# Moving the convolution of the next block from the last to the second step of an eight-step block

### What is the reference?

```python
def _attn_ref(x, weight):            # x [2, 4096, 192], weight [8 heads, 7 taps]
    w = softmax of weight over the taps          # written out with exp, sum + 1e-09
    x_pad = np.concatenate([np.zeros((B, pad, D), dtype=np.float32), x], axis=1)
    idx = np.arange(S)[:, None] + np.arange(K)[None, :]
    x_unf = x_pad[:, idx, :].reshape(B, S, K, H, group)
    return np.einsum('hk,bskhg->bshg', w, x_unf).reshape(B, S, D)

def _moe_ref(x, w_in, w_out):        # w_in [192, 2048], w_out [2048, 192]
    h = x @ w_in
    g = np.maximum(0.01 * h, h)
    return g @ w_out

def _moe2_ref(x, w_in, w_out, a, b):
    h = x @ w_in
    h2 = h * h
    h3 = h2 * h
    P = a[0] + a[1] * h + a[2] * h2 + a[3] * h3
    Q = 1.0 + np.abs(b[0]) * np.abs(h) + np.abs(b[1]) * h2
    return (P / (Q + 1e-06)) @ w_out

def reference(...):
    x = _attn_ref(x, weight).reshape(B * S, D)
    x = _moe_ref(x, moe_w_in, moe_w_out)
    return _moe2_ref(x, moe2_w_in, moe2_w_out, moe2_a, moe2_b)
```

### What was edited?

The convolution of a block is issued in the second step of an eight-step block (phase 1) in place of the last (phase 7). It is still made ahead of the transposes that read it, five steps before them where it was seven. In the step with the convolution, two of the ten rounds of `down_first` now stand between the two 64-row parts of the convolution, and the other eight behind the second part; before, all ten stood behind the second part. ScalarE's two copies of the convolution move with it. The number of convolutions made by rows stays at 13.

```diff
-CONV_AT, XT_AT, SPLIT_AT, FOLD_AT, OUT_AT = 7, 6, 7, 2, 3
+CONV_AT, XT_AT, SPLIT_AT, FOLD_AT, OUT_AT = 1, 6, 7, 2, 3
...
             if n < STEPS - 1:
                 return 1 if n == CONV_1 else 2 if n == CONV_2 else -1
-            return (n + LEAD + STEPS + XT_AT - CONV_AT) // STEPS if n % STEPS == CONV_AT else -1
+            return (n + LEAD + XT_AT - CONV_AT) // STEPS if n % STEPS == CONV_AT else -1
...
                         if leaves:
                             transpose_out_by_rows(o0, first)
-                        if transposes or leaves:
+                        if special:
                             down_first(n, 0 if first else AHEAD, AHEAD if first else 10)
-                    if convolves:
-                        down_first(n, 0, 10)
                     if convolves:
                         pe.wait_ge(s_conv_a, conv_block(n) + 1)
                         pe.wait_ge(s_conv_b, conv_block(n) - 1)
```

### Where does the old version spend its time?

How to read it: one execution, slowest core, us unless ns; L and a number is a source line. 1 busy time by engine, 2 the same in 40 slices (tenths; PEclk the granted TensorE clock), 3 DMA queues, 4 the chain that set the end, 5 groups by cost and what they waited for, 6 DMA issues and landing times.

```text
span 1233.5 us, 24636 instructions
## 1 busy us (share of the span) xinstructions
PE 1202.2 (97%) x10548; PEld 989.5 (80%) x10548; DVE 1137.5 (92%) x911; ACT 1048.2 (85%) x1056; POOL 617.5 (50%) x270
## 2 busy tenths in 40 slices
PE   8999999999999999999999999999999999999887
PEld 7888887878888787888878888788887878878666
DVE  7689999999999999999999999999999999999998
ACT  7788988888888888988888888888888889888775
POOL 0045554545455455454545455455554545545565
PEclk9999999999999999999999999999999999999989
DMA  9200000000000000000000000000000000000000
GB/s 223 59 15 1 1 28 2 28 2 1 28 1 28 1 27 2 2 28 1 28 2 1 28 1 28 1 16 13 2 28 1 28 2 1 14 1 15 1 1 26
DMA packets 24185, 21.99 MB, mean 18 GB/s; under 512 B 1715, under 2 KB 22797, under 8 KB 24077
## 3 DMA queue, kind: packets, MB, share of 16 engines
q1 hardware_dynamic: 23933, 20.32, 6.1%
q10 hardware_dynamic: 144, 0.10, 0.0%
HBM read 14.12 MB, written 6.29 MB: 17 GB/s over the span
## 4 chain that ended last, share of the span: by engine, by line
PE 54%; DVE 25%; ACT 9%; POOL 6%; issue 5%; DMA 0%; SPq 0%; DVEq 0%; POOLq 0%; ACTq 0%
PE acc L1112 24%; PE h L1048 21%; DVE hi L768 6%; DVE den L780 5%; DVE den L774 4%; DVE pol L786 3%; POOL den L425 3%; POOL lo L430 3%; DVE pol L788 3%; ACT rec L526 3%; ACT rec L532 3%; PE h L1025 3%; PE h L943 2%; ACT hi L585 1%; ACT h L581 1%
## 5 line engine op out<-in xcount | busy, mean ns | idle before, releaser
L1048 PE MATMUL h<-xs,wa 64*128 64x512 f32 x3944 | 542.8, 389 | 6.5 <-DVE xs L749 5.1
L425 POOL TENSOR_TENSOR den<-den,rec 128x1024 f32<-128x1024 f32 x123 | 297.8, 2421 | 452.5 <-ACT den L514 452.5
L1048 PEld LDWEIGHTS h<-xs,wa 64*128 64x128 f32 x3944 | 391.3, 184 | 91.6 <-issue 11.0
L1112 PE MATMUL acc<-hi,wb 64*128 64x512 f32 x2784 | 422.7, 391 | 0.3 <-DVE xs L755 0.3
L430 POOL TENSOR_TENSOR lo<-den,rec 128x1024 fp32r<-128x1024 f32 x122 | 293.4, 2405 | 141.2 <-DVE den L780 141.2
L1112 PEld LDWEIGHTS acc<-hi,wb 64*128 64x128 f32 x2784 | 258.9, 185 | 48.1 <-issue 0.7
L1112 PE MATMUL acc<-lo,wb 64*128 64x512 f32 x1856 | 287.2, 387 | 0.0
L768 DVE SCALAR_TENSOR_TENSOR hi<-pol,coef_a,rec 128x1024 fp32r<-128x1024 f32 x118 | 228.8, 1939 | 32.8 <-issue 15.1
L1112 PEld LDWEIGHTS acc<-lo,wb 64*128 64x128 f32 x1856 | 175.0, 184 | 36.3
L780 DVE SCALAR_TENSOR_TENSOR den<-pol,coef_a,den 128x1024 f32<-128x1024 f32 x118 | 189.5, 1606 | 0.0
L526 ACT ACTIVATE rec<-den,one 128x1024 f32<-128x1024 f32 x123 | 141.4, 1150 | 40.8 <-POOL den L425 40.8
(11 more groups left out here) (150 smaller groups left out, 784.3 us busy)
## 6 DMA issues: line engine op xcount, KB each, us to landing
out<-out_tok SPq DMA_DIRECT2D x15, 384.0 KB, 2.8
spare<-in_x SPq DMA_DIRECT2D x16, 247.5 KB
rec<-in_moe_w_out SPq DMA_DIRECT2D x4, 384.0 KB, 9.0
spare<-in_x SPq DMA_DIRECT2D x16, 82.5 KB
spare<-in_x SPq DMA_DIRECT2D x16, 78.0 KB
pol<-in_moe_w_out SPq DMA_DIRECT2D x3, 384.0 KB, 8.7
den<-in_moe_w_in SPq DMA_DIRECT2D x2, 512.0 KB, 8.6
rec<-in_moe_w_in SPq DMA_DIRECT2D x4, 256.0 KB, 9.0
```

Of the source, the lines that this page charges most:

```text
L425: nc.gpsimd.tensor_tensor(den_of(n)[:, :], den_of(n)[:, :], rec_of(n)[:, :], ALU.mult).then_inc(s_den, 1)
L1048: return T.matmul(dst[:, half, :], wa[m][here, (0, 1, 0, 2, 3)[j], f * P:(f + 1) * P], x_part, start=(j == 0 and rows == half), stop=(j == ...
L1112: return T.matmul(acc[m][:, bank, :], w, g[here, half * COLS:(half + 1) * COLS], start=start and j in (0, 6), stop=pair0 % STEPS == STEPS ...
```

### What were the times without the change?

| | before |
|---|---|
| time, median of 3 (us) | 1231.51 (1231.02 to 1231.59) |
| profiled execution, its own time (us) | 1235.26 |
| its span (us) | 1233.5 |
| TensorE granted clock, mean | 0.994 |
| PE busy | 1202.2 us, 97% |
| VectorE busy | 1137.5 us, 92% |
| ScalarE busy | 1048.2 us, 85% |
| GpSimd busy | 617.5 us, 50% |
| PE, convolution by rows (L943), 416 matmuls in 13 steps | 27.8 us busy |

### What was predicted before the run?

TensorE was taken to bound most steps, but VectorE the end of the last step. The time before, 1231.5 us, plus 22.9 for weight loads and 2 for ScalarE's delay, gave about 1256 us, range 1248 to 1263.

### Did it help?

Slower: a run takes 2.2% more time than it did.

| | before | changed |
|---|---|---|
| time, median (us) | 1231.55 (1231.02 to 1232.85, 4 runs) | 1260.64 (1257.83 to 1263.39, 4 runs) |
| ratio of the times | | 1.0225, 95% interval 1.0207 to 1.0244 |
| profiled execution, its own time and span (us) | 1235.26, 1233.5 | 1259.64, 1257.9 |
| granted clock in the profiled execution, mean | 0.994 | 0.995 |
| VectorE's idle time before the polynomial product L786 (us) | 5.0 | 19.6 |

The kernel is slower by 29.1 us. Eight steps are one block. Starts of VectorE's line 788 twelve blocks apart, in steps 10 and 106, give the mean length of a block. The first fence is the timeline of the kernel before, the second that of the changed kernel (start, length, engine, line).

The account below looks back on a forecast made before the run.

Parts of the forecast that it names:

- Taking the convolution out of the last step gives back about nothing: Last step: the convolution lies in a hole set by VectorE's chain, 9.53 us with or without it, so removal gains about nothing.
- the convolution's weight loads, 1.76 us: Second step: TensorE has no hole, so two parts of 0.88 us each add 1.76 us, 22.9 us over thirteen convolutions.
- The two waits that the convolution had in the last step: Second step: neither the 0.66 us wait for the leaky low part nor the 0.26 us between row parts should be seen.
- the sum: Whole kernel: 1231.5 + 22.9 for weight loads + 2 for ScalarE's delay, about 1256 us.
- ScalarE must wait for the convolution before it copies: Second step: ScalarE's polynomial start and all behind it come later, estimated 0.1 to 0.3 us a block, 2 us in all.
- The way to the other side: Last step: hole closes as VectorE's chain runs earlier, waits of 0.66 and 0.26 us vanish, about 1220 us; faster: chance 0.04.

### Why was the prediction right?

I predicted 1256 us, 1248 to 1263, slower with a chance of 0.91; measured were 1260.6 us against 1231.5. The main cause: the convolution's work on TensorE lay in a hole of the last step of a block, where TensorE waits for VectorE, and now lies in the second step, which TensorE bounds. With three quarters of the convolution's work left out, the kernel with it in the last step kept its 74.40 us a block, and the kernel with it in the second step went from 76.45 to 75.26 us.

- **Taking the convolution out of the last step gives back about nothing.** Right. With the convolution or without, 9.53 us pass from the start of VectorE's leaky low part to the first up projection of the next block; TensorE's weight loads wait 1.60 us there in place of 0.32. This could be read before the change: the last such step of the kernel had no convolution left to make and was just as long. That VectorE's split is in the chain that sets this was shown by cutting the split to 64 of 512 columns: 15 us less in the changed kernel, under 2 us in the one before, whose convolution fills the hole.
- **In the second step the convolution's weight loads, 1.76 us, come on top, because TensorE has no wait there.** Right. The step grew from 8.63 to 10.32 us, by 1.69 us, 22.0 us in thirteen blocks against 22.9 in the sum.
- **The two waits that the convolution had in the last step, 0.66 us for VectorE's leaky low part and 0.26 us between its two row parts, will not be seen in the second.** Right: the leaky low part is ready when the convolution starts, and the two rounds of down projections between the row parts cover the second wait. With the convolution moved but all ten rounds left behind it, that wait was back (3.5 us in all) and a block took 76.80 us, 0.35 more.
- **ScalarE must wait for the convolution before it copies, so that its polynomial start and all behind it come later: 0.1 to 0.3 us a block, 2 us in all.** The delay was there, but its size was put too small, and in the third step it doesn't come through the polynomial. ScalarE waits 1.10 us for the convolution, and VectorE's polynomial then 1.28 us; the longer second step takes up that wait. But one of GpSimd's two products comes later against VectorE's work too, and an operation of VectorE beside it, the residue of the quotient, takes 2.21 us instead of 1.39. The leaky low part behind this is late, and TensorE's weight loads wait 0.29 and 0.35 us for it in the third and fourth step. These two steps grew by 0.18 and 0.19 us, 0.37 us a block or 4.8 us in all. With a quarter of the convolution about as much was left over: 0.86 us a block above the same work in the last step, of which some 0.44 us are its remaining loads. The path is read from the rows: no run moved the copies or GpSimd's product alone.
- **What the sum did not have.** The blocks explain 26.8 of the 29.1 us, and the sum had 24.9. One timed execution of the changed kernel had a mean granted clock of 0.999 and took 1257.83 us, 26.3 us above before; the other three had 0.995 or 0.996 and took 1259.6 to 1263.4 us. Of the kernel before, seven executions with 0.999 took 1231.6 to 1232.0 us, and one with 0.993 took 1237.6. So the last 2 to 3 us go with the clock of the timed executions. In both profiled executions the granted clock was 1.00 (2.4 GHz) up to the last 86 us, 84 in the changed kernel, and lower only in them (a mean of 0.92 in the kernel before). TensorE was less busy there: 35.8 us of the first 43, against 343 of the 347 us ahead of them. What made the clock lower more often in the changed kernel is open. The 4 to 5 us by which the prediction was low are these two terms: about 2 us of late work in the third and fourth step, and 2 to 3 us that go with the clock.
- **The way to the other side,** that the hole closes when the convolution leaves and 1220 us come out, did not happen: 9.53 us still pass, and the 0.66 us wait for the leaky low part still stands in the last step, now before an up projection.

One thing I had wrong in an experiment, though not in the prediction. I held it to be harmless in the last step to put two rounds of down projections between the row parts of the convolution. With that alone, and the convolution left where it was, the kernel took 1244.0 us (ratio 1.0095), 12 us more, of which 8.5 us are in the blocks: the rounds there wait 0.70 us for VectorE to read the accumulator that they overwrite, and the second part of the convolution then waits with them. The wait that the hole had left was only 0.32 us.

The repeated wait is of the kind that the Trainium skill, "Perfetto Trace Analysis", section "Optimization Strategy", calls a consistent bubble: the same gap, again and again, on the engine that should be full, which can mean that there is no buffer for the next tile. The trace agrees as far as it goes: the changed kernel's 1.60 us come once a block, before the up projection that needs the one PSUM buffer of the second MLP's hidden pair, until VectorE's last polynomial product is done with it. No run gave that pair a second buffer. The same section of the Trainium skill says that interleaving stretches whose most contended engines differ may help. The kernel before does something of the kind within its last step, where the convolution is TensorE's work beside VectorE's chain; the change undoes it, which cost 26.8 us by the blocks.

### What carries over to other kernels?

Before moving work of the busiest engine, look at what ends its wait at the end of the step that it leaves, and best look for an instance of that step in the same trace that lacks the work: if it is just as long, the work is free there. An engine that is 97% busy over the span can still have a hole once a block, and work belongs into it. How much fits is set by the wait that is left behind it (here 0.32 us of a weight load, of which the matmuls felt 0.1), and an order of instructions that helps in one step can hurt in another where the same instructions wait for something else. Work that is moved also shifts the other engines against each other: look for instructions that got longer without having more to do.

### What did the runs show of the hardware that I had not expected?

Sixteen weight loads of the convolution took 0.88 us in the last step (0.055 us each), and 1.01 and 1.02 us in the second, where other work runs up to them. Leaving 24 of 32 out gave back 1.19 us a block there, where 24 x 0.055 is 1.32 us.

VectorE's residue (L780) ended 1.09 us after GpSimd's product (L425) had ended, whether it had started 0.30 us before that end (it took 1.39 us) or 1.12 us before it (2.21 us). VectorE's L788, from 527.97 us on in the changed kernel, lies wholly beside L425 and took 1.28 us as ever.

VectorE's subtraction out of PSUM took 0.69 us on 512 columns and 0.22 us on 64: about 0.15 us of it do not depend on the columns, an estimate from these two lengths ((0.69 - 0.22) / 448 us a column, times 64, taken from 0.22), so that cutting an operation to an eighth saved two thirds of it.
